# A convolution and rational-activation FFN kernel with another prologue: tile 0 summed by accumulating transposes, tile 1 by DMAs

**Profiler page.** How to read it: one execution, slowest core, us unless ns; L and a number is a source line. 1 busy time by engine, 2 the same in 40 slices (tenths; PEclk the granted TensorE clock), 3 DMA queues, 4 the chain that set the end, 5 groups by cost and what they waited for, 6 DMA issues and landing times.

```text
span 1354.9 us, 19118 instructions
## 1 busy us (share of the span) xinstructions
PE 1313.9 (97%) x6944; PEld 1183.6 (87%) x6944; DVE 1179.1 (87%) x826; ACT 1266.8 (93%) x1042; POOL 1073.5 (79%) x675
## 2 busy tenths in 40 slices
PE   6399999999999999999999999999999999999998
PEld 3298999999999999999999999999999999999998
DVE  6478899889989888988998988988988988988876
ACT  4489999999999999999999999999999999999997
POOL 7777888888888888888888888888888888887422
PEclk9699999999999999999999999999999999999999
DMA  6344454464464464454465455455445446444332
GB/s 212 79 88 94 118 137 100 113 137 92 106 137 114 99 137 111 90 134 117 96 137 120 90 125 125 100 124 130 90 115 134 101 114 137 87 105 104 82 70 70
DMA packets 35710, 151.45 MB, mean 112 GB/s; under 512 B 3952, under 2 KB 10352, under 8 KB 35696
## 3 DMA queue, kind: packets, MB, share of 16 engines
q0 software_dynamic: 18288, 99.88, 37.4%
q1 hardware_dynamic: 17120, 51.39, 11.4%
q10 hardware_dynamic: 288, 0.00, 0.0%
HBM read 38.80 MB, written 12.58 MB: 38 GB/s over the span
## 4 chain that ended last, share of the span: by engine, by line
PE 89%; ACT 4%; POOL 3%; DMA 2%; issue 1%; DVE 1%; SPq 0%; POOLq 0%; ACTq 0%
PE ops L722 46%; PE hps L712 41%; DMA den<-beta 1%; POOL conv L337 1%; POOL prod L333 1%; PE hps L688 1%; ACT num L514 1%; PE hps L695 1%; ACT den L480 1%; ACT beta L509 1%; ACT den L506 1%; DMA xwin<-in_x_windows 1%; ACT den L483 1%; DVE num L645 0%; PE ops L789 0%
## 5 line engine op out<-in xcount | busy, mean ns | idle before, releaser
L722 PE MATMUL ops<-wo,gate 128*128 128x192 f32 x4072 | 695.6, 327 | 19.7 <-DVE xt_hl L601 17.1
L722 PEld LDWEIGHTS ops<-wo,gate 128*128 128x128 f32 x4072 | 674.1, 190 | 37.2 <-DVE xt_hl L601 17.6
L645 DVE TENSOR_TENSOR num<-num,hps 128x1536 f32<-128x1536 f32 (+1 forms) x192 | 301.4, 1570 | 136.6 <-ACT num L514 136.6
L337 POOL TENSOR_TENSOR conv<-conv,prod 128x768 f32<-128x768 f32 (+1 forms) x192 | 397.3, 2069 | 15.0
L629 DVE SCALAR_TENSOR_TENSOR gate<-num,coef,den 128x1536 f32<-128x1536 f32 x191 | 396.6, 2076 | 9.2 <-ACT den L483 8.2
L333 POOL TENSOR_TENSOR prod<-xwin,taps 128x768 f32<-128x768 f32 (+1 forms) x192 | 337.3, 1757 | 3.5
L648 DVE SCALAR_TENSOR_TENSOR num<-num,coef,hps 128x1536 f32<-128x1536 f32 (+1 forms) x192 | 314.3, 1637 | 6.8
L514 ACT ACTIVATE num<-hps,coef 128x1536 f32<-128x1536 f32 (+1 forms) x192 | 286.7, 1493 | 0.0
L480 ACT ACTIVATE den<-den 128x1536 f32<-128x1536 f32 x191 | 258.3, 1352 | 22.4 <-DMA den<-beta 22.4
L483 ACT ACTIVATE den<-den 128x1536 f32<-128x1536 f32 x191 | 257.4, 1348 | 5.1
L355 POOL DMA_DIRECT2D den<-beta x127 | 111.9, 881 | 186.2 <-ACT beta L509 170.8
(11 more groups left out here) (66 smaller groups left out, 751.2 us busy)
## 6 DMA issues: line engine op xcount, KB each, us to landing
den<-beta POOLq DMA_DIRECT2D x127, 768.0 KB, 5.8
xwin<-in_x_windows SPq DMA_DIRECT2D x32, 960.0 KB, 4.7
out<-out_sb SPq DMA_DIRECT2D x31, 384.0 KB, 5.8
taps_raw<-in_weight_gen SPq DMA_DIRECT2D x32, 112.0 KB, 5.5
num<-in_w_in SPq DMA_DIRECT2D x4, 512.0 KB, 9.8
wo<-in_w_out SPq DMA_DIRECT2D x1, 1536.0 KB, 14.4
out<-out_sb SPq DMA_DIRECT2D x2, 192.0 KB, 1.9
coef<-in_a ACTq DMA_DIRECT2D x1, 2.0 KB, 2.9
```

Of the source, the lines that this page charges most:

```text
L337: pool.tensor_tensor(conv[parity][:, cols], conv[parity][:, cols], prod[k % 2][:, cols], ALU.add).then_inc(conv_steps, 1)
L645: dve.tensor_tensor(slot(num, g), slot(num, g), h_of(q), ALU.mult).then_inc(num2_ready, 1)
L722: last = pe.matmul(ops[:, j // 2, (j % 2) * D:(j % 2 + 1) * D], gate[:, g % GATE_RING, n * COLS + j * P:n * COLS + (j + 1) * P], wo[:, c, ...
```

**Old kernel.**

| | before |
|---|---|
| median of 3 runs (lowest to highest) | 1356.23 us (1355.95 to 1357.15) |
| span of the profiled execution | 1354.9 us |
| TensorE matmuls busy | 1313.9 us (97%) |
| ScalarE busy | 1266.8 us (93%) |
| VectorE busy | 1179.1 us (87%) |
| GpSimd busy | 1073.5 us (79%) |
| TensorE in the chain that ended last | 89% |

**Reference program.**

```python
def _attn_ref(x, weight_gen):          # (4, 4096, 192), (4, 4096, 8, 7)
    w = softmax over the 7 taps of weight_gen, with 1e-9 added to the sum
    x_pad = 6 zero tokens ahead of each sequence
    out[b, s, h*24 + g] = sum_k w[b, s, h, k] * x_pad[b, s + k, h*24 + g]

def _moe_ref(x, w_in, w_out, a, b):    # x: 16384 x 192, d_ff 2048
    h = x @ w_in
    P = a[0] + a[1] * h + a[2] * h**2 + a[3] * h**3
    Q = 1.0 + abs(b[0]) * abs(h) + abs(b[1]) * h**2
    return (P / (Q + 1e-06)) @ w_out

def reference(x, weight_gen, w_in, w_out, a, b):
    return _moe_ref(_attn_ref(x, weight_gen), w_in, w_out, a, b)
```

**Change tried.** VectorE makes all seven products of tile 0's convolution and no sums: TensorE transposes each product and adds the transposes in PSUM. GpSimd then makes the seven products of tile 1, which three rounds of accumulating DMAs add (six rows to three, then two pairs, then the last two). The low part of w_in is made by VectorE as a subtraction, in five pieces. The denominators of tile 0's groups 0 and 1 are made on VectorE, with no DMA and no GpSimd. Tile 1's transposes move to the end of tile 0, tile 2's convolution is spread differently over tile 0 and the start of tile 1, and the loads of the first two taps go out from ScalarE's queue instead of SyncE's. The w_in stage moves from the numerators' buffer to the gates'.

```diff
+        first_prod = [num_row[:, k * ROW:(k + 1) * ROW] for k in range(TAPS)]
+        second_row = sb("second_row", [P, TAPS * ROW])
+        second_prod = [second_row[:, k * ROW:(k + 1) * ROW] for k in range(TAPS)]
...
+            if isinstance(t, int) and (t, q) in ((0, 0), (TILES - 1, GROUPS - 1)):
+                return False
+            return q in DMA_GROUPS
+        def beta_on_dve(t, q):
+            return isinstance(t, int) and t == 0 and q < 2
...
-            load_taps(0, 0)
-            load_taps(1, 1)
...
+            def second_product_of(k):
+                pool.tensor_tensor(second_prod[k].rearrange("p (n g) -> p n g", g=HEAD_DIM), shifted(xwin[1], k),
+                                   tap(taps[1], k), ALU.mult).then_inc(second_products, 1)
+            def second_half():
+                half = 3 * ROW
+                pool.wait_ge(second_products, 6)
+                pool.dma_start(second_row[:, 0:half], second_row[:, half:2 * half], accum_op=ALU.add,
+                               max_dma_last_dim=ROW).then_inc(second_half_sum, 16)
+            def second_pairs():
+                pool.wait_ge(second_half_sum, 16)
+                pool.wait_ge(second_products, TAPS)
+                for n, (to, of) in enumerate(((0, 1), (2, 6))):
+                    pool.dma_start(second_prod[to], second_prod[of], accum_op=ALU.add).then_inc(second_pair_sums[n], 16)
+            def second_end():
+                for n in range(2):
+                    pool.wait_ge(second_pair_sums[n], 16)
+                pool.dma_start(second_prod[0], second_prod[2], accum_op=ALU.add).then_inc(second_sum, 16)
+            pool.wait_ge(first_conv, FIRST_CONV_STEPS)
+            pool.wait_ge(pre_taps, 2)
+            pool.wait_ge(x_loaded[1], after_dmas(1, 1))
+            for k in range(TAPS):
+                second_product_of(k)
+                if k == 5:
+                    second_half()
             pool.wait_ge(coef_ready, 1)
             def group(t, odd, q, first):
...
+            tile(1, 1, second=True)
...
+            FIRST_STEPS_OF = (range(0), range(0, 2), range(2, 4), range(4, 6), range(6, 9), range(9, 9))
+            SECOND_REST = range(9, CONV_STEPS)
+            def tile(t, odd, first=False, second=False, conv_ahead=True, taps_ahead=True):
+                done = CONV_STEPS * t
+                if second:
+                    for n in SECOND_REST:
...
+            for s in range(2):
+                act.dma_start(taps_raw[s][:, :], taps_part[:, s * TAPW:(s + 1) * TAPW]).then_inc(taps_loaded[s], 16)
...
-            wi_lo_piece(0)
+            hi_part0(0, 0, ops[:, 0, :])
+            hi_part1(0, 0, ops[:, 1, :])
             wi_hi_piece(2)
-            wi_lo_piece(1)
-            wi_hi_piece(3)
-            wi_lo_piece(2)
-            hi_part1(0, 0, hps[:, BANK1, :])
-            hi_part0(0, 0)
-            act.wait_ge(pre_sub, 3)
...
+                    if beta_on_dve(t, q):
+                        act.activation(slot(den, g), h_of(q), ACT.Abs).then_inc(abs_ready, 1)
+                        act.activation(slot(num, g), h_of(q), ACT.Identity, scale=coef[:, 3:4],
+                                       bias=coef[:, 2:3]).then_inc(lin_ready, 1)
+                        if q == 0:
+                            wi_hi_piece(3)
+                            act.wait_ge(pre_sub, 3)
+                            tap_exp(taps[0], pre_exp)
+                        continue
...
             def pre_conv():
-                cols = slice(0, DVE_HEADS * HEAD_DIM)
-                def product(k):
-                    to = heads(dprod[k % 3]) if k else heads(conv[0])
-                    dve.tensor_tensor(to[:, 0:DVE_HEADS, :], shifted(xwin[0], k)[:, 0:DVE_HEADS, :],
-                                      tap(taps[0], k)[:, 0:DVE_HEADS, :], ALU.mult).then_inc(conv_by_dve, 1)
                 dve.wait_ge(pre_taps, 1)
                 dve.wait_ge(x_loaded[0], after_dmas(0, 0))
-                product(0)
-                product(1)
-                for k in range(1, TAPS):
-                    if k + 1 < TAPS:
-                        product(k + 1)
-                    dve.wait_ge(conv_by_dve, 2 * k)
-                    dve.tensor_tensor(conv[0][:, cols], conv[0][:, cols], dprod[k % 3][:, cols],
-                                      ALU.add).then_inc(conv_by_dve, 1)
-            def lo_part0(s, parity):
-                dve.wait_ge(xt_hi_ready, 2 * s + 2)
-                dve.tensor_tensor(xt_lo[parity][:, :], hps[:, BANK0, :], xt_hi[parity][:, :].bitcast(F32),
+                for k in range(TAPS):
+                    dve.tensor_tensor(first_prod[k].rearrange("p (n g) -> p n g", g=HEAD_DIM), shifted(xwin[0], k),
+                                      tap(taps[0], k), ALU.mult).then_inc(first_conv, 1)
+            def wi_lo_piece(piece, start, stop):
+                units = slice(start, stop)
+                dve.wait_ge(wi_hi_ready, piece + 1)
+                dve.tensor_tensor(wi_lo[:, :, units], wi_stage[:, :, units], wi_hi[:, :, units].bitcast(F32),
+                                  ALU.subtract).then_inc(wi_lo_ready, 1)
+            def lo_part0(parity, bank, hi_parts):
+                dve.wait_ge(xt_hi_ready, hi_parts)
+                dve.tensor_tensor(xt_lo[parity][:, :], bank, xt_hi[parity][:, :].bitcast(F32),
                                   ALU.subtract).then_inc(xt_lo_ready, 1)
-            def lo_part1(s, parity, bank):
-                dve.wait_ge(xt_hi_ready, 2 * s + 1)
...
             pre_softmax_start(0, 0)
             pre_softmax_start(1, 1)
             pre_softmax_end(0, 0)
+            pre_conv()
+            wi_lo_piece(0, 0, PIECE // 2)
             pre_softmax_end(1, 1)
-            pre_conv()
+            lo_part0(0, ops[:, 0, :], 1)
+            lo_part1(0, ops[:, 1, :], 2)
+            wi_lo_piece(0, PIECE // 2, PIECE)
+            wi_lo_piece(1, PIECE, 2 * PIECE)
             dve.wait_ge(root_guess, 1)
...
+                    if beta_on_dve(t, q):
+                        dve.wait_ge(abs_ready, q + 1)
+                        dve.tensor_scalar(slot(beta, g), slot(den, g), absb[:, 1:2], absb[:, 0:1],
+                                          ALU.mult, ALU.add).then_inc(first_beta, 1)
+                        dve.wait_ge(first_beta, q + 1)
+                        dve.tensor_tensor(slot(den, g), slot(den, g), slot(beta, g),
+                                          ALU.mult).then_inc(q_by_dve if q else first_q, 1)
+                        if q == 0:
+                            wi_lo_piece(3, 3 * PIECE, FF)
+                            pre_softmax_end(2, 0)
+                    elif q not in POOL_GROUPS + DMA_GROUPS:
...
+            def first_transposes():
+                for k in range(TAPS):
+                    pe.wait_ge(first_conv, k + 1)
+                    flags = dict(stop=k == TAPS - 1, is_transpose=True, skip_group_check=True)
+                    for j in range(TOK):
+                        last = pe.matmul(ops[:, 0, j * P:(j + 1) * P], first_prod[k][:, j * D:j * D + P], ident[:, :],
+                                         start=(k == 0 and j == 0), **flags)
+                    if k == TAPS - 1:
+                        last.then_inc(xt_ps0, 1)
+                    for j in range(TOK):
+                        last = pe.matmul(ops[0:D1, 1, j * P:(j + 1) * P], first_prod[k][:, j * D + P:(j + 1) * D],
+                                         ident[:, :], start=(k == 0 and j == 0), **flags)
+                last.then_inc(xt_ps1, 1)
+            def first_group():
+                units = [slice(n * P, (n + 1) * P) for n in range(GROUP_CHUNKS[0])]
+                for n, u in enumerate(units):
+                    if n == 0:
+                        pe.wait_ge(xt_hi_ready, 1)
+                    pe.matmul(hps[:, n, :], wi_hi[:, 0, u], xt_hi[0][:, :], start=True, stop=False)
+                    if n != 1:
+                        pe.wait_ge(wi_lo_ready, 1 if n == 0 else 2)
+                    pe.matmul(hps[:, n, :], wi_lo[:, 0, u], xt_hi[0][:, :], start=False, stop=False)
+                pe.wait_ge(xt_lo_ready, 2)
+                for n, u in enumerate(units):
+                    pe.matmul(hps[:, n, :], wi_hi[:, 0, u], xt_lo[0][:, :], start=False, stop=False)
+                    pe.matmul(hps[:, n, :], wi_hi[:, 1, u], xt_hl[0][:, :], start=False, stop=False)
+                    last = pe.matmul(hps[:, n, :], wi_lo[:, 1, u], xt_hl[0][:, :], start=False, stop=True)
...
+            def first_tile():
+                first_group()
+                for q in range(1, GROUPS):
+                    if q >= 2:
+                        pe.wait_ge(h_used, q - 1)
+                    first_product(q, 0, True)
+                    if q == GROUPS - 1:
+                        pe.wait_ge(xt_lo_ready, 3)
+                        transpose0(second_prod[0], hps[:, BANK0, :])
+                    if q == LAG:
+                        pe.wait_ge(wo_loaded, 16)
```

(160 more changed lines are left out.)

45 lines of the change are left out of this document (12 added, 33 removed).

**Effect.** Run time went down by 0.89%.

| | before | after |
|---|---|---|
| median (lowest to highest), 4 runs | 1356.09 us (1355.80 to 1357.15) | 1344.42 us (1340.63 to 1348.11) |
| span of the profiled execution | 1354.9 us | 1346.2 us |
| TensorE matmuls busy | 1313.9 us | 1311.2 us |
| VectorE busy | 1179.1 us | 1190.0 us |
| GpSimd busy | 1073.5 us | 1057.5 us |

After over before is 0.9911, 95% interval 0.9885 to 0.9937: 11.7 us faster by the medians, where 20.5 us were forecast. The four executions lie at two levels, 1340.6 and 1340.8, 1348.0 and 1348.1 us (mean granted clock of TensorE 0.996 and 0.994, and 0.991 in both of the slower ones), which is why the interval is wide; the profile is of one at the upper level, and why they differ was not found.

The account below looks back on a forecast made before the run. TensorE was taken to bound the kernel after tile 0; the second product near 42 us, less some 5.5 us given back, starts tile 1 near 67 against 87.61 us: 20.5 us off 1356.2 gives 1335.5 us, between 1327 and 1344 us.

Parts of the forecast that it names:

- A microsecond won before tile 1 is a microsecond of the end: After the first tile TensorE sets the time, busy for all 42.00 us of a later stretch, so earlier savings carry through.
- The wait that the change removes: Tile 0: group 0's denominator DMA, issued at 46.12 us behind tile 1's GpSimd convolution, lands 9.90 us later.
- The sum of passes up to the second product (42 us): Tile 0: products, splitting, ScalarE and VectorE passes, softmax and gate let the second product start near 42 us, 26 us earlier.
- The give-back of 5.5 us: Before tile 1: group waits, low clock, DMAs, chained additions and late VectorE return some 5.5 us; tile 1 starts near 67 us.
- The last subtraction: End of the forecast: about 20.5 us less, taken from 1356.2 us, gives 1335.5 us.
- Three chained additions on the same GpSimd queue: Tile 1's row: additions each landing as late as 9.90 us delay tile 2's convolution; TensorE waits, 1360 us; slower 0.04.

**Why the prediction was right in direction and wrong in size.**

The forecast was 1335.5 us, between 1327 and 1344 us; the kernel took 1344.42 us, faster as forecast but just outside the range; two of its four executions (1340.63 and 1340.83 us) were inside. The main cause of the gain is that tile 0's first groups no longer wait behind tile 1's full convolution on GpSimd: with that convolution cut down in the kernel before, and nothing else changed, the time fell by 14.0 us. The main cause of the shortfall is that VectorE, on which the new prologue puts the work, is held by GpSimd's instructions: with nearly all of GpSimd's early work left out of the changed kernel, its time fell by 14.2 us, to 1330.3 us.

- **A microsecond won before tile 1 is a microsecond of the end.** Right: TensorE is busy for all 42.00 us of the stretch from 152 us on in both kernels, tile 1 starts 9.0 us earlier in the profiled execution (78.32 against 87.31 us), and its span is 8.7 us shorter. With GpSimd nearly silent tile 1 started 14.1 us earlier still, and the span fell by 17.0 us, 2.1 of the rest being waits of TensorE that are gone inside tile 1. The rule has a limit: with only tile 1's products and additions taken off GpSimd, tile 1 started 12.3 us earlier and the span fell by 10.0 us; TensorE then waited 2.2 us for GpSimd's convolution of tile 2.
- **The wait that the change removes.** Right. In the kernel before the DMA of group 0's denominator was issued at 46.12 us, when GpSimd had finished tile 1's convolution. With that convolution cut to one of seven products, and nothing else changed, the DMA went out at 36.55 us, the second product started at 55.38 instead of 67.84 us, and the time fell from 1355.9 to 1342.0 us.
- **The sum of passes up to the second product (42 us).** This is the step that failed. As a sum of unheld passes it was right: with GpSimd's early products, sums and adding DMAs left out the second product started at 43.14 us and tile 1 at 64.20 us, near the forecast's 42 and 67, and the time was 1330.3 us. In the changed kernel it starts at 53.05 us. The sum priced each VectorE pass at its free length, and left out the term for what GpSimd does at the same time. Between 20 and 53 us six passes or pairs take 11.9 us more than with GpSimd nearly silent: the pair of low-weight pieces 3.85 against 1.83, the next piece 2.46 against 1.22, the tap subtraction 2.76 against 0.39, group 1's linear pass 2.06 against 0.81, its denominator product 4.97 against 1.22, group 0's gate 3.09 against 1.81 us. The second product starts 9.9 us later, 0.6 of which are a later start of the splitting. The trace of the kernel before already had both lengths: VectorE's products of 528 elements took 0.71 us once, which is what the forecast went by, and about 1.1 us six times beside GpSimd's work, and group 1's denominator product, free at 1.22 us, took 3.09:

```profile
13.23 1.11 DVE L578 TENSOR_TENSOR gate<-xwin,taps 128x528 f32<-128x528 f32 x1
...
48.42 3.09 DVE L653 TENSOR_TENSOR den<-den,beta 128x1024 f32<-128x1024 f32 x1 [5.39 <-POOL beta L362]
```

- **The give-back of 5.5 us.** Right in size, in part by luck: 25.3 us from the second product to tile 1, 25 forecast. The forecast named the low clock, the waits for DMAs and VectorE reaching tile 1 late. With GpSimd nearly silent the same stretch took 21.1 us. In the changed kernel it also contains held passes, which the forecast did not have: the second gate took 3.10 us against 1.28, the third 2.48 against 1.81. The last subtraction has a slip: 1356.2 less 20.5 is 1335.7, not 1335.5 us.
- **"Three chained additions on the same GpSimd queue" as the danger.** Not the bound here: with the four adding DMAs left out the time was 1342.6 us, not told apart from 1344.4 us. GpSimd's computing mattered more: with tile 2's steps alone left out of tile 0, and the additions kept, the kernel took 1336.9 us, 7.6 us less. The additions are the next bound: in that kernel TensorE waited 2.3 us for the last of them, and the second product to tile 1 still took 25.1 us.
- **Denominators on VectorE.** Put back on the DMA, the kernel took 1348.9 us. GpSimd issued that DMA at 31.56 us already, but it landed 15.81 us later; the first 1152 KB addition had gone out 2.8 us ahead of it. So the new order on GpSimd and the front carry 7.1 us together; the VectorE denominators' own share, between 0.8 and 8.3 us, is not settled.

The Trainium skill, SBUF — State Buffer, section "Who interferes with whom", states that a VectorE instruction with two SBUF inputs contends with a GpSimd instruction that reads SBUF, and that the ports they share are an exclusive lock. The traces agree for GpSimd's computing: the gate with two SBUF operands ended 1.6 us after the GpSimd product that it ran into, close to its free 1.81 us, while the pass of 1536 elements with a PSUM operand took 1.74 to 1.76 us in all 128 places of every kernel.

What stays open: what the issue of the adding DMAs costs by itself, how the shortfall divides between tile 1's and tile 2's work on GpSimd, and the shares of the denominators and of the shorter front in the gain, since the changed kernel's own times spread over 7.5 us (1340.63 to 1348.11) for a reason that was not found. No kernel was tried that does all of the work and keeps GpSimd out of VectorE's way.

**What to carry to other kernels.**

When work moves to an engine, price its passes by what the neighbouring engine will do in that very stretch: here VectorE's SBUF passes have a free length and a held one, 1.22 and 4.97 us for the same shape. A page of averages hides it, since the held engine counts as busy: VectorE's timeline shows no idle time between 31 and 71 us, and was late all the same. Compare the lengths of one form of instruction across the trace before adding them up; where the shortest and the longest differ by a multiple, look at what the other engines did.

**What was not expected of the hardware.**

- One VectorE pass seems to have been held while GpSimd only issued DMAs: the denominator product of group 1 at 44.91 us in the changed kernel began when no GpSimd computation ran (the last had ended at 44.33, the next began at 46.10) and ended at 49.88 us, where its free 1.22 us would have ended at 46.13 us. It is no rule: two gates that ran beside the issue of one DMA, with no GpSimd computing, took their free 1.81 us (at 39.83 us, with GpSimd nearly silent) and 1.28 us (at 58.33 us, with the denominators put back on GpSimd). What decides was not found.
- Tiny passes are held as well: one on a 128x1 operand took 1.31 us where it took 0.22 us with GpSimd nearly silent, and the linear pass with one SBUF tensor took 2.06 against 0.81 us.
- GpSimd pays too: its product of 768 elements took 1.54 us free and 2.42 us against a VectorE pass, its sums up to 3.35 us.
- An accumulating DMA of 768 KB, 5.8 us in the median, took 15.81 us when it was issued 2.8 us after one of 1152 KB, which itself took 14.8 us.
